# Three reorderings in a two-mixture kernel: a's sum behind the tile sums, other orders where the second mixture begins, other last slots

## The chip, the core and the metric

The kernel runs on one core of one Trainium2 chip. A core has a matrix engine (TensorE, PE in the rows, with its weight loads as PEld), a vector engine (VectorE, DVE), an activation engine (ScalarE, ACT), a general engine (GpSimd, POOL) and SyncE (SP), which here only starts DMA transfers. Each engine works through its own list of instructions in order; semaphores hold one engine back until another has come far enough. PE writes its results to eight PSUM banks. The metric is device time in microseconds (us) of the whole program, less is better.

## What is computed

The reference has three parts: a small linear attention over 2304 tokens of width 512, a gated mixture without nonlinearity, and a mixture of four experts with ReLU.

```python
def _moe_ref(x, w1, w2, w3, w_out):
    a = x @ w1
    b = x @ w2
    h = a * b @ w3
    return (h @ w_out)

def _moe2_ref(x, domain_probs, w1, w2):
    p = domain_probs / (domain_probs.sum(-1, keepdims=True) + 1e-09)
    out = zeros
    for e in range(4):
        h = np.maximum(x @ w1[e], 0.0)
        out += p[:, e:e + 1] * (h @ w2[e])
    return out
```

All is float32. x is 2304 x 512; w1 and w2 of either mixture are 512 x 1024, w3 is 1024 x 1024.

## The kernel before

**Precision.** Every operand of a product is held as two fp32r parts, HI (made by ACT or POOL) and LO (operand minus HI, made by DVE or POOL). A product of two operands is three matmuls, on lines 1166, 1167 and 1168 (hi*hi, hi*lo, lo*hi, in `three`). PE is therefore seen as triples of these lines.

**Tiling.** The 2304 tokens are 6 blocks of 384, taken as 3 pairs (pb = 0, 1, 2). Both mixtures compute a 2 x 2 block result (C11, C12, C21, C22) with seven products in place of eight: A11·B11, S2·T2, A12·B21, S1·T1, S3·T3, A22·T4, S4·B22. A and S forms come from weights (tile uf, or uf_last for the last slice), and POOL makes them (`weight_sums` into the tile sums, `weight_form`, lines 360 to 380). B and T forms come from x (tiles xf0 to xf2, with xf_raw holding differences before their split, one tile for each pair), in the places where `form_hi` (ACT, 549), `form_lo` (DVE 874, POOL 398) and `t_form` (DVE 864, POOL 406) stand. Each product is two triples of matmuls of 384 columns. The X bank (two, by turns) gathers A11·B11, then S2·T2, S3·T3, A22·T4; the Y bank A12·B21, the Z bank S1·T1 and then S4·B22. Between them ACT copies the X bank (`snapshot`, line 552: 0 after A11, 1 after S2, 2 after S3), since a later product goes on top of it, and DVE adds a copy to another bank: `a_first`/`c11_part` (927, 974), `a_second`/`c12_part` (935, 968), `c22_part` (895).

**First mixture.** w3 and w_out are multiplied together beforehand. A unit n is a slice m of 128 of the 1024 columns for a pair of blocks; there are 24 (NM), the last six with slices 6 and 7 by turns. C11 and C12 are a, C21 and C22 are b. DVE multiplies them (`gate`, 912), ACT and DVE split the result into the tile g (560, 918), and `mix_out` on PE makes eight tiles of 128 x 384 (two blocks, four feature tiles) in a ring of three banks, O_BANK. DVE adds each tile into whole (`mix_add`, 944), which later is x for the second mixture. Tile t takes the bank of tile t - 3, so PE waits before tile 3 until `mix_add` has taken tile 0. PE's slot n (`mix_slot`) is A11(n), A22(n-1), S4(n-1), S2(n), A12(n), the eight tiles of n-1, S1(n), S3(n). DVE's slot n is c22 of n-1, gate, a_second, gate, two gate_lo, a_first(n), then the eight sums of `mix_add(n-1)` where n is over 3. `a_first` makes a of C11 of the unit that is now in the banks and frees the Y bank and snapshot 0 (semaphore c11_ready); the gate that reads it comes one slot later.

**Second mixture.** 48 units e (NE): 16 slices of 256 hidden columns, three pairs each. ReLU is taken as hT in hi (ACT, 603) and lo (DVE, 962). PE's `slot(e)` makes A11 of the next unit, then A22 and S4 of unit e (`behind`), S2 of the next, `project(e)` and A12, S1, S3 of the next. `project(e)` is six tiles (128 tokens x 512), each six matmuls of 512 columns, in the same ring of three banks; tiles 0 to 2 read C11 and C21 of hT, tiles 3 to 5 C22 and C12. DVE adds each tile, scaled by the expert's share, to acc (`add_out`, 1000 for the first slice, 1002 after). u2 holds the weights of `project` (POOL, `u2_rows`, 412 and 415, the first from the tile u_first). The last call, `slot(48, ahead=False)`, is only A22, S4 and `project(48)`. SP stores each of 18 tiles of acc as its last sum is done.

**The way from one to the other.** The x forms of the second mixture are made while the last units of the first are under way; the order of these steps on ACT, DVE and POOL is written out by hand between the slots. For pair 1 these are `form_hi(4, ...)`, `form_lo(4, ...)`, `t_form(4, ...)`, for pair 2 the same with 5. PE waits for a form with f_ready.

## Time and profile before

| | us |
|---|---|
| runs, median of 3 (lowest, highest) | 1135.0 (1133.59, 1135.19) |
| profiled execution, its own time | 1133.92 |
| span of its instructions | 1131.8 |
| PE busy in the span | 1116.3 |
| DVE, POOL, ACT busy in the span | 696.3, 393.7, 318.5 |

The profiled execution is an ordinary run, between the lowest and the highest of the three; 2.1 us of it lie outside the span of its instructions. The clock that TensorE was granted is at its upper level (2.4 GHz) in all 40 slices of the page. PE counts as busy nearly all the time, so what can be saved without less work is in the few places where a row of PE shows an idle time before it or starts later than the spacing of its neighbours.

### The profile page before, as it was taken

Reading aid. Unit: us, or ns where it says so; the run is one execution under the profiler, and the core shown is the slowest. Engines: PE = TensorE matmul, PEld = TensorE weight load, DVE = VectorE, ACT = ScalarE, POOL = GpSimd, SP = SyncE. Lnnn points to the kernel's source line nnn. Section 1 sums busy time; section 2 is a strip of 40 time slices with the busy share of each in tenths; the row PEclk is TensorE's granted clock in tenths of the full one; section 3 lists DMA queues with packets and bytes.
Section 4 is the critical chain, followed back from the end, with each engine's and each line's share of the span. In section 5 each row is a group of like instructions: output and inputs, shape, how many; then the busy total and the mean of one; then the engine's idle time right before and its main releaser. Section 6 shows DMA issues by size and latency. Waiting matters only on the chain.

```text
span 1131.8 us, 16686 instructions
## 1 busy us (share of the span) xinstructions
PE 1116.3 (99%) x6160; PEld 1018.1 (90%) x6160; DVE 696.3 (62%) x1085; ACT 318.5 (28%) x641; POOL 393.7 (35%) x509
## 2 busy tenths in 40 slices
PE   8999999999999999999999999999999999999998
PEld 7877999999999989889999899998899998899997
DVE  6779667676678875555555555555555555555555
ACT  5788621212214331122221122211122211222211
POOL 1582332344353843324223132341323422224210
PEclk9999999999999999999999999999999999999999
DMA  7840000000000101001000010010100101001012
GB/s 291 315 159 1 20 10 10 19 20 19 19 20 1 56 1 38 20 19 37 19 19 21 16 37 19 19 37 0 37 19 19 37 0 37 19 19 37 1 56 112
DMA packets 12604, 46.76 MB, mean 41 GB/s; under 512 B 1552, under 2 KB 1552, under 8 KB 11536
## 3 DMA queue, kind: packets, MB, share of 16 engines
q1 hardware_dynamic: 12560, 46.18, 11.6%
q8 instruction: 27, 0.44, 0.2%
q14 instruction: 17, 0.14, 0.0%
HBM read 41.46 MB, written 4.72 MB: 41 GB/s over the span
## 4 chain that ended last, share of the span: by engine, by line
PE 93%; DVE 3%; issue 1%; POOL 1%; ACT 1%; DMA 1%; SPq 0%; DVEq 0%; ACTq 0%
PE bank L1166 31%; PE bank L1167 30%; PE bank L1168 30%; PE bank L1210 1%; DVE whole L944 1%; PE bank L1236 1%; POOL qb L342 1%; DMA wout_raw<-in_moe_w_out 1%; PE bank L1223 1%; DVE qsum L831 0%; PE bank L1195 0%; DVE xf L874 0%; DVE xf_raw L864 0%; DVE acc L1000 0%; POOL qb L349 0%
## 5 line engine op out<-in xcount | busy, mean ns | idle before, releaser
L1166 PE MATMUL bank<-xf,uf 128*128 128x384 f32 x966 | 324.4, 336 | 5.8 <-issue 2.2
L1168 PE MATMUL bank<-xf,uf 128*128 128x384 f32 x966 | 323.4, 335 | 0.0
L1167 PE MATMUL bank<-xf,uf 128*128 128x384 f32 x966 | 323.1, 334 | 0.0
L1002 DVE SCALAR_TENSOR_TENSOR acc<-bank,pg,acc 128x512 f32<-128x512 f32 x270 | 202.7, 751 | 169.5 <-PE bank L1168 169.4
L603 ACT ACTIVATE hT<-bank 128x384 fp32r<-128x384 f32 x192 | 94.2, 490 | 508.1 <-DVE bank L974 439.0
L1168 PE MATMUL bank<-u,hT 128*128 128x512 f32 x576 | 225.0, 391 | 0.0
L1167 PE MATMUL bank<-u,hT 128*128 128x512 f32 x576 | 224.9, 391 | 0.0
L1166 PE MATMUL bank<-u,hT 128*128 128x512 f32 x576 | 224.2, 389 | 0.2 <-issue 0.2
L1166 PEld LDWEIGHTS bank<-xf,uf 128*128 128x128 f32 x966 | 181.3, 188 | 11.1 <-issue 5.9
L1167 PEld LDWEIGHTS bank<-xf,uf 128*128 128x128 f32 x966 | 181.4, 188 | 1.8
L1168 PEld LDWEIGHTS bank<-xf,uf 128*128 128x128 f32 x966 | 181.3, 188 | 0.0
L552 ACT ACTIVATE snap<-bank 128x384 f32<-128x384 f32 x216 | 105.9, 491 | 227.4 <-PE bank L1168 227.4
L962 DVE SCALAR_TENSOR_TENSOR hT<-bank,hT 128x384 fp32r<-128x384 f32 x192 | 107.1, 558 | 99.0 <-ACT hT L603 94.4
L378 POOL TENSOR_SCALAR uf<-stage 128x256 fp32r<-128x256 f32 x69 | 29.5, 428 | 386.0 <-PE bank L1168 385.9
L1168 PEld LDWEIGHTS bank<-u,hT 128*128 128x128 f32 x576 | 108.1, 188 | 22.6
L1166 PEld LDWEIGHTS bank<-u,hT 128*128 128x128 f32 x576 | 108.2, 188 | 22.3 <-issue 0.5
L1167 PEld LDWEIGHTS bank<-u,hT 128*128 128x128 f32 x576 | 108.1, 188 | 21.6
L895 DVE TENSOR_TENSOR bank<-bank,snap 128x384 f32<-128x384 f32 x72 | 40.8, 566 | 79.3 <-ACT snap L552 76.8
L944 DVE TENSOR_TENSOR whole<-bank,whole 128x384 f32<-128x384 f32 x168 | 85.7, 554 | 0.2 <-PE bank L1168 0.2
L380 POOL TENSOR_TENSOR uf<-sums,uf 128x256 fp32r<-128x256 f32 x92 | 68.0, 740 | 7.7
L378 POOL TENSOR_SCALAR uf<-sums 128x256 fp32r<-128x256 f32 x92 | 38.3, 416 | 58.2 <-PE bank L1168 58.2
L1166 PE MATMUL bank<-g,wf 128*128 128x384 f32 x168 | 58.1, 346 | 0.0
(106 smaller groups left out, 1186.3 us busy)
## 6 DMA issues: line engine op xcount, KB each, us to landing
stage<-in_exp_w SPq DMA_DIRECT2D x16, 512.0 KB, 3.3
u_raw<-in_exp_w SPq DMA_DIRECT2D x15, 512.0 KB, 3.3
kT<-in_k SPq DMA_DIRECT2D x4, 1152.0 KB, 8.3
qb<-in_q SPq DMA_DIRECT2D x6, 768.0 KB, 6.9
out<-acc SPq DMA_DIRECT2D x18, 256.0 KB, 2.0
vb<-in_v SPq DMA_DIRECT2D x4, 1024.0 KB, 5.7
stage<-in_moe_w SPq DMA_DIRECT2D x8, 512.0 KB, 3.3
stage<-in_moe_w3t SPq DMA_DIRECT2D x4, 512.0 KB, 3.4
```

What stands on the lines that cost most here:

```text
L342: nc.gpsimd.tensor_tensor(raw, raw, qmax[i % 2][:].unsqueeze(2).broadcast_to((P, TT * H, D)), ALU.subtract).then_inc(q_shifted, 1)
L378: nc.gpsimd.tensor_scalar(to[:, form, HI], of, 1.0, 0.0, ALU.mult, ALU.add).then_inc(pool_hi, 1)
L380: nc.gpsimd.tensor_tensor(to[:, form, LO], of, to[:, form, HI].bitcast(F32), ALU.subtract).then_inc(form_ready[form], 1)
L552: nc.scalar.activation(snap[:, i, :], ps[:, 0:TB], ACT.Copy).then_inc(snapped[i], 1)
L603: nc.scalar.activation(hT[:, HI, j, th, :], ps[:, 0:TB], ACT.Relu).then_inc(hi_done[blk], 1)
L895: nc.vector.tensor_tensor(W_BANK[:, 0:TB], Z_BANK[:, 0:TB], snap[:, 2, :], ALU.add).then_inc(c22_ready, 1)
L944: nc.vector.tensor_tensor(to, O_BANK[(MIX_TILES * n + t) % TT][:, 0:TB], to, ALU.add).then_inc(mix_added, 1)
L962: nc.vector.scalar_tensor_tensor(hT[:, LO, j, th, :], ps[:, 0:TB], 0.0, hT[:, HI, j, th, :].bitcast(F32), ALU.max, ALU.subtract).then_inc( ...
L1002: nc.vector.scalar_tensor_tensor(acc[:, tile, :], O_BANK[t % TT], scale, acc[:, tile, :], ALU.mult, ALU.add).then_inc(acc_added, 1)
L1166: nc.tensor.matmul(ps, w_hi_, x_hi_, start=start, stop=False, skip_group_check=onto)
L1167: nc.tensor.matmul(ps, w_hi_, x_lo_, start=False, stop=False, skip_group_check=onto)
L1168: return nc.tensor.matmul(ps, w_lo_, x_hi_, start=False, stop=stop, skip_group_check=onto)
```

## The change

It has three parts, and no instruction of an engine that computes is added or taken away.

1. **a's sum behind the tile sums.** In DVE's `mix_slot`, `a_first(n)` stands behind `mix_add(n-1)` instead of ahead of it, in the 20 slots where both are there.
2. **Where the second mixture begins.** On DVE, `mix_c22(23)`, the c22 sum of the first mixture's last unit, moves ahead of `t_form(4, T4)` (the argument `added` keeps `mix_slot` from making it again). ACT makes `form_hi(4, T4)` behind the seven steps of `slot_begin(1)` and two forms of pair 2. DVE takes the third tile of the first `project` before `form_lo(4, T3)`, and `form_lo(5, T2)` goes behind `begin_c(1)` and `form_lo(4, T4)`.
3. **Last slots.** PE's last full slot and the one behind it are written as `last_slots`: tiles 0 to 2 of `project(47)` come before S3, A12, S1 and A22 of the last unit, tiles 3 to 5 behind them, then S4 and `project(48)`. ACT and DVE have orders that go with it. ACT's copy of C22 waits for all tiles of `project(47)`, and S1 on PE waits for the lo part of C12 of unit 47.

On DVE, around the end of the first mixture's slot 23. The row of whole_57 is `mix_add`, a_sb from bank is `a_first` (L927, now L935), xf_raw_53 is `t_form(4, T1)`, then T2 and T4, and the sum into bank is c22 (L895, now L903). Before:

```order
L918 TENSOR_TENSOR g<-bank,g 128x384 x2
L927 TENSOR_TENSOR a_sb<-bank,snap 128x384
L944 TENSOR_TENSOR whole_57<-bank,whole_57 128x384 x8
L864 TENSOR_TENSOR xf_raw_53<-whole_56 128x768
L864 TENSOR_TENSOR xf_raw_53<-whole_56,xf_raw_53 128x768 x2
L895 TENSOR_TENSOR bank<-bank,snap 128x384
```

and after:

```order
L926 TENSOR_TENSOR g<-bank,g 128x384 x2
L952 TENSOR_TENSOR whole_57<-bank,whole_57 128x384 x8
L935 TENSOR_TENSOR a_sb<-bank,snap 128x384
L872 TENSOR_TENSOR xf_raw_53<-whole_56 128x768
L872 TENSOR_TENSOR xf_raw_53<-whole_56,xf_raw_53 128x768
L903 TENSOR_TENSOR bank<-bank,snap 128x384
L872 TENSOR_TENSOR xf_raw_53<-whole_56,xf_raw_53 128x768
```

The sum of a has changed places with the eight tile sums, and c22 with the last of three differences.

On DVE, in and behind the first `project`. acc rows are tiles of `add_out(1)`, xf_50 is `form_lo(4, T3)` and later `form_lo(4, T4)`, xf_51 is `form_lo(5, T2)`, L974 (L983) and the row behind it are `begin_c(1)`. Before:

```order
L1000 TENSOR_SCALAR acc<-bank,pg 128x512 x2
L874 TENSOR_TENSOR xf_50<-xf_raw_53,xf_50 128x768
L1000 TENSOR_SCALAR acc<-bank,pg 128x512
L864 TENSOR_TENSOR xf_raw_54<-whole_57,xf_raw_54 128x768
L1000 TENSOR_SCALAR acc<-bank,pg 128x512
L864 TENSOR_TENSOR xf_raw_54<-whole_57,xf_raw_54 128x768
L1000 TENSOR_SCALAR acc<-bank,pg 128x512 x2
L874 TENSOR_TENSOR xf_51<-xf_raw_54,xf_51 128x768
L974 TENSOR_TENSOR bank<-bank,snap 128x384
L962 SCALAR_TENSOR_TENSOR hT<-bank,hT 128x384
L874 TENSOR_TENSOR xf_50<-xf_raw_53,xf_50 128x768
L895 TENSOR_TENSOR bank<-bank,snap 128x384
```

and after:

```order
L1009 TENSOR_SCALAR acc<-bank,pg 128x512 x3
L882 TENSOR_TENSOR xf_50<-xf_raw_53,xf_50 128x768
L1009 TENSOR_SCALAR acc<-bank,pg 128x512
L872 TENSOR_TENSOR xf_raw_54<-whole_57,xf_raw_54 128x768
L1009 TENSOR_SCALAR acc<-bank,pg 128x512
L872 TENSOR_TENSOR xf_raw_54<-whole_57,xf_raw_54 128x768
L1009 TENSOR_SCALAR acc<-bank,pg 128x512
L983 TENSOR_TENSOR bank<-bank,snap 128x384
L971 SCALAR_TENSOR_TENSOR hT<-bank,hT 128x384
L882 TENSOR_TENSOR xf_50<-xf_raw_53,xf_50 128x768
L882 TENSOR_TENSOR xf_51<-xf_raw_54,xf_51 128x768
L903 TENSOR_TENSOR bank<-bank,snap 128x384
```

Three tiles are taken before the first form, and `form_lo(5, T2)` now stands between `form_lo(4, T4)` and c22 of unit 2.

On DVE at the end of the program, from the tiles of `project(47)` (acc) on; L895 (L903) is c22 of the last unit, L968 (L977) its c12. Before:

```order
L1002 SCALAR_TENSOR_TENSOR acc<-bank,pg,acc 128x512 x6
L974 TENSOR_TENSOR bank<-bank,snap 128x384
L962 SCALAR_TENSOR_TENSOR hT<-bank,hT 128x384
L895 TENSOR_TENSOR bank<-bank,snap 128x384
L962 SCALAR_TENSOR_TENSOR hT<-bank,hT 128x384 x2
L968 TENSOR_TENSOR bank<-bank,snap 128x384
L962 SCALAR_TENSOR_TENSOR hT<-bank,hT 128x384
L1002 SCALAR_TENSOR_TENSOR acc<-bank,pg,acc 128x512 x6
```

and after:

```order
L1011 SCALAR_TENSOR_TENSOR acc<-bank,pg,acc 128x512 x3
L983 TENSOR_TENSOR bank<-bank,snap 128x384
L971 SCALAR_TENSOR_TENSOR hT<-bank,hT 128x384
L903 TENSOR_TENSOR bank<-bank,snap 128x384
L971 SCALAR_TENSOR_TENSOR hT<-bank,hT 128x384
L1011 SCALAR_TENSOR_TENSOR acc<-bank,pg,acc 128x512 x3
L971 SCALAR_TENSOR_TENSOR hT<-bank,hT 128x384
L977 TENSOR_TENSOR bank<-bank,snap 128x384
L971 SCALAR_TENSOR_TENSOR hT<-bank,hT 128x384
L1011 SCALAR_TENSOR_TENSOR acc<-bank,pg,acc 128x512 x6
```

C11, c22 and C21 of the last unit now lie between the two halves of the tiles of `project(47)`.

The diff, without the parts that only drop the argument `ahead`:

```diff
@@ -767,10 +765,10 @@
             form_hi(4, T1)
             form_hi(4, T3)
             relu_c11(0)
-            form_hi(4, T4)
             slot_begin(1, 1)
             form_hi(5, B11)
             form_hi(5, B21)
+            form_hi(4, T4)
             form_hi(5, T1)
             form_hi(5, T2)
             relu_c11(1)
@@ -784,9 +782,19 @@
             with act.Fori(1, NG // 2 - 1) as gp:
                 for s in range(1, 2 * NPB + 1):
                     slot(gp * (2 * NPB) + s, s % 2)
-            for s in range(1, 2 * NPB):
+            for s in range(1, 2 * NPB - 1):
                 slot(NE - 2 * NPB + s, s % 2)
-            slot_begin(NE, 0, ahead=False)
+            slot_begin(NE - 1, 1)
+            act.wait_ge(prod[S3], NM + NE)
+            snapshot(2, X_BANK[1])
+            relu_c11(NE - 1)
+            act.wait_ge(prod[A22], NM + NE)
+            relu_hi(C21, 1, 0, X_BANK[1])
+            act.wait_ge(c22_ready, NM + NE)
+            act.wait_ge(out_ready, (NE - 1) * PAIR_TILES)
+            relu_hi(C22, 1, 1, W_BANK)
+            act.wait_ge(c12_ready, NM + NE)
+            relu_hi(C12, 0, 1, Z_BANK)
 
         @block.vector
         def _(dve):
@@ -943,18 +951,19 @@
                     to = whole[pb][:, t // KD, t % KD, :]
                     nc.vector.tensor_tensor(to, O_BANK[(MIX_TILES * n + t) % TT][:, 0:TB], to, ALU.add).then_inc(mix_added, 1)
 
-            def mix_slot(n, ahead=True):
-
-                mix_c22(n - 1)
+            def mix_slot(n, ahead=True, added=False):
+
+                if not added:
+                    mix_c22(n - 1)
                 gate(n - 1, 0)
                 a_second(n - 1)
                 gate(n - 1, 1)
                 gate_lo(n - 1, 0)
                 gate_lo(n - 1, 1)
+                if n > NPB:
+                    mix_add(n - 1)
                 if ahead:
                     a_first(n)
-                if n > NPB:
-                    mix_add(n - 1)
 
             def relu_lo(blk, j, th, ps, e):
 
@@ -1114,8 +1123,9 @@
             mix_slot(NM - 1)
             t_form(4, T1)
             t_form(4, T2)
+            mix_c22(NM - 1)
             t_form(4, T4)
-            mix_slot(NM, ahead=False)
+            mix_slot(NM, ahead=False, added=True)
             nc.vector.memset(token[:, 0:1], 0.0).then_inc(acc_added, O0)
             form_lo(4, T2)
             begin_c(0)
@@ -1123,16 +1133,16 @@
             dve.wait_ge(pchain, 4)
             finish_c(1, 1)
             t_form(5, T1)
-            add_out(1, 0, 0, True, 0, 2)
+            add_out(1, 0, 0, True, 0, 3)
             form_lo(4, T3)
-            add_out(1, 0, 0, True, 2, 3)
+            add_out(1, 0, 0, True, 3, 4)
             t_form(5, T2)
-            add_out(1, 0, 0, True, 3, 4)
+            add_out(1, 0, 0, True, 4, 5)
             t_form(5, T4)
-            add_out(1, 0, 0, True, 4, 6)
-            form_lo(5, T2)
+            add_out(1, 0, 0, True, 5, 6)
             begin_c(1)
             form_lo(4, T4)
+            form_lo(5, T2)
             finish_c(2, 0)
             t_form(5, T3)
             add_out(2, 1, 0, True, 0, 2)
@@ -1152,12 +1162,22 @@
                     finish_c(e, s % 2)
                     add_out(e, (s - 1) % NPB, gp, False)
                     begin_c(e)
-            for s in range(1, 2 * NPB + 1):
+            for s in range(1, 2 * NPB - 1):
                 e = NE - 2 * NPB + s
                 finish_c(e, s % 2)
                 add_out(e, (s - 1) % NPB, NG // 2 - 1, False)
-                if s < 2 * NPB:
-                    begin_c(e)
+                begin_c(e)
+            finish_c(NE - 1, 1)
+            add_out(NE - 1, NPB - 2, NG // 2 - 1, False, 0, TT)
+            begin_c(NE - 1)
+            c22_part(NM + NE)
+            relu_lo(C21, 1, 0, X_BANK[1], NE)
+            add_out(NE - 1, NPB - 2, NG // 2 - 1, False, TT)
+            relu_lo(C22, 1, 1, W_BANK, NE)
+            dve.wait_ge(snapped[1], NM + NE)
+            c12_part(NM + NE)
+            relu_lo(C12, 0, 1, Z_BANK, NE)
+            add_out(NE, NPB - 1, NG // 2 - 1, False)
 
         @block.tensor
         def _(pe):
@@ -1344,9 +1364,9 @@
                     pe.wait_ge(form_ready[form], gi + KF + 1)
                 pe.wait_ge(f_ready[pb][of], 2)
 
-            def project(e):
-
-                for t in range(PAIR_TILES):
+            def project(e, t0=0, t1=PAIR_TILES):
+
+                for t in range(t0, t1):
                     th, col = t // TT, (t % TT) * P
                     if t == 0:
                         pe.wait_ge(lo_done[C11], e)
+                product(uf, A12, B21, pb, Y_BANK, True)
+                operands(gi, pb, S1, T1)
+                product(uf, S1, T1, pb, Z_BANK, True)
+                operands(gi, pb, S3, T3)
+                pe.wait_ge(snapped[1], n + 1)
+                product(uf, S3, T3, pb, now, False)
+
+            def last_slots():
+
+                n, e, gi, pb, now = NM + NE - 1, NE - 1, NG - 1, NPB - 1, X_BANK[1]
+                operands(gi, pb, A11, B11)
+                product(uf, A11, B11, pb, now, True)
+                behind(n, gi, pb - 1, X_BANK[0])
+                operands(gi, pb, S2, T2)
+                pe.wait_ge(snapped[0], n + 1)
+                product(uf, S2, T2, pb, now, False)
+                project(e, 0, TT)
+                operands(gi, pb, S3, T3)
+                pe.wait_ge(snapped[1], n + 1)
+                product(uf, S3, T3, pb, now, False)
+                operands(gi, pb, A12, B21)
+                product(uf, A12, B21, pb, Y_BANK, True)
+                pe.wait_ge(lo_done[C12], e)
+                operands(gi, pb, S1, T1)
+                product(uf, S1, T1, pb, Z_BANK, True)
+                operands(gi, pb, A22, T4)
+                pe.wait_ge(snapped[2], n + 1)
+                product(uf, A22, T4, pb, now, False)
+                project(e, TT)
+                operands(gi, pb, S4, B22)
+                pe.wait_ge(c22_ready, n + 1)
+                product(uf, S4, B22, pb, Z_BANK, False)
+                project(NE)
 
             pe.wait_ge(warm_zeroed, 1)
             for _ in range(WARM):
@@ -1505,9 +1549,9 @@
             with pe.Fori(0, NG // 2 - 1) as gp:
                 for s in range(1, 2 * NPB + 1):
                     slot(gp * (2 * NPB) + s, gp * 2 + s // NPB, s % NPB, s % 2)
-            for s in range(1, 2 * NPB):
+            for s in range(1, 2 * NPB - 1):
                 slot(NE - 2 * NPB + s, NG - 2 + s // NPB, s % NPB, s % 2)
-            slot(NE, NG, 0, 0, ahead=False)
+            last_slots()
 
 
```

## Rows read from the trace of the kernel before

**Rows 1.** The page, busy time and share of the span of each engine.
```profile
PE 1116.3 (99%) x6160; PEld 1018.1 (90%) x6160; DVE 696.3 (62%) x1085; ACT 318.5 (28%) x641; POOL 393.7 (35%) x509
```

**Rows 2.** Groups by line: weight loads of mix_out; busy, mean ns | idle before, releasers.
```profile
L1166 PEld LDWEIGHTS bank<-g,wf 128*128 128x128 f32 x168 | 31.5, 187 | 4.4 <-DVE whole L944 3.4
```

**Rows 3.** Timeline of a steady slot: start, length, engine, line [idle before <-releaser].
```profile
216.14 0.33 PE L1168 MATMUL bank<-g,wf 128*128 128x384 f32 x1
216.33 0.55 DVE L927 TENSOR_TENSOR a_sb<-bank,snap 128x384 f32<-128x384 f32 x1
216.80 1.48 DVE L944 TENSOR_TENSOR whole<-bank,whole 128x384 f32<-128x384 f32 x3
217.18 0.34 PE L1168 MATMUL bank<-g,wf 128*128 128x384 f32 x1
217.40 0.45 PE L1166 MATMUL bank<-g,wf 128*128 128x384 f32 x1
217.68 0.34 PE L1167 MATMUL bank<-g,wf 128*128 128x384 f32 x1
...
223.43 0.49 ACT L552 ACTIVATE snap<-bank 128x384 f32<-128x384 f32 x1 [0.55 <-PE bank L1168]
```

**Rows 4.** Timeline: tile 3 in slot 4 and in slot 23, first and last of 20.
```profile
147.79 0.44 PE L1166 MATMUL bank<-g,wf 128*128 128x384 f32 x1
...
368.34 0.45 PE L1166 MATMUL bank<-g,wf 128*128 128x384 f32 x1
```

**Rows 5.** Timeline of slot 19: POOL's form A12 of the last slice, and its first product.
```profile
318.35 0.74 POOL L380 TENSOR_TENSOR uf_last<-stage,uf_last 128x256 fp32r<-128x256 f32 x1
319.16 0.43 PE L1166 MATMUL bank<-xf,uf_last 128*128 128x384 f32 x1
```

**Rows 6.** Timeline: c22 and S4 of units 22 and 23; 373.93 is `t_form(4, T4)`.
```profile
362.73 0.56 DVE L895 TENSOR_TENSOR bank<-bank,snap 128x384 f32<-128x384 f32 x1
363.62 0.33 PE L1166 MATMUL bank<-xf,uf 128*128 128x384 f32 x1
...
373.93 1.27 DVE L864 TENSOR_TENSOR xf_raw<-whole,xf_raw 128x768 f32<-128x768 f32 x1
375.13 0.55 DVE L895 TENSOR_TENSOR bank<-bank,snap 128x384 f32<-128x384 f32 x1
375.74 0.45 PE L1166 MATMUL bank<-xf,uf_last 128*128 128x384 f32 x1 [0.33 <-DVE bank L895]
```

**Rows 7.** Timeline: first slot of the second mixture, copies, forms and products.
```profile
385.22 1.05 POOL L412 TENSOR_SCALAR u<-u_first 128x1024 fp32r<-128x1024 f32 x1 [3.53 <-DMA u_first<-in_exp_w]
386.31 0.95 DVE L874 TENSOR_TENSOR xf<-xf_raw,xf 128x768 fp32r<-128x768 f32 x1
386.96 0.44 PE L1166 MATMUL bank<-xf,uf 128*128 128x384 f32 x1 [0.52 <-ACT snap L552]
387.17 0.56 DVE L895 TENSOR_TENSOR bank<-bank,snap 128x384 f32<-128x384 f32 x1
```

**Rows 8.** Line 415 (lo part of u2): ns least/median/most, first and last start.
```profile
L415 POOL TENSOR_TENSOR u<-u_raw,u x15: 2391/2393/2401, 432.7 to 1084.0; 128x1024 fp32r<-128x1024 f32 x15
L415 POOL TENSOR_TENSOR u<-u_first,u x1: 3167/3167/3167, 386.4 to 386.4; 128x1024 fp32r<-128x1024 f32 x1
```

**Rows 9.** Timeline: first project, DVE's forms behind it, and A22 of unit 2.
```profile
393.85 2.63 DVE L874 TENSOR_TENSOR xf<-xf_raw,xf 128x768 fp32r<-128x768 f32 x1
...
400.77 0.94 DVE L874 TENSOR_TENSOR xf<-xf_raw,xf 128x768 fp32r<-128x768 f32 x1
...
403.23 0.95 DVE L874 TENSOR_TENSOR xf<-xf_raw,xf 128x768 fp32r<-128x768 f32 x1
...
404.23 0.45 PE L1166 MATMUL bank<-xf,uf 128*128 128x384 f32 x1 [1.20 <-DVE xf L874]
```

**Rows 10.** Timeline of the last slot: A22, then the first matmul of project(48).
```profile
1117.62 0.41 PE L1166 MATMUL bank<-xf,uf 128*128 128x384 f32 x1 [0.67 <-ACT snap L552]
...
1120.12 0.47 PE L1166 MATMUL bank<-u,hT 128*128 128x512 f32 x1 [0.18 <-issue]
```

35 lines of the change are left out of this document (12 added, 23 removed).

## The prediction

> **What bounds the kernel now.** I read the page first: PE is busy for 99% of the span [rows 1], so only time in which PE stands or starts late can be won. Next the groups by line, for idle time in front of PE's operations, and then the timeline at each such place. Two measures are wanted. In a run without waits six matmuls of 384 columns take 217.18 - 216.14 = 1.04 us, so 0.173 each, while a row lasts 0.33: the idle time that a row names is 0.16 short of the start that was lost. And the matmul behind a delayed one comes 0.28 later in place of 0.173 [rows 3], a restart of 0.11. A wait thus costs its row's idle + 0.16 + 0.11. There are three places.
>
> *Steady slots of the first mixture.* Tile 3 starts at 217.40 where the spacing wanted 217.35, and pays the restart: 0.16 in all. It waits for the bank that the first tile sum empties. The matmuls of tile 0 end at 216.14 + 0.33 = 216.47, but DVE is then making the sum of a (216.33) and starts the tile sums at 216.80 [rows 3]. The same wait comes back in slots 4 to 23, 20 times with slot 19 in a weaker form, first at 147.79 and last at 368.34 [rows 4]; the weight loads before these tiles stood idle for 4.4 us, 3.4 of it for this releaser [rows 2]. 20 x 0.16 = **3.2 us**.
>
> *Where the second mixture begins.* S4 of unit 23 waits for c22, 0.33 + 0.27 = 0.60 [rows 6]. A22 of unit 1 waits for a copy by ACT, 0.52 + 0.27 = 0.79 [rows 7]. A22 of unit 2 waits for `form_lo(4, T4)`, 1.20 + 0.27 = 1.47 [rows 9]. Together **2.86 us**.
>
> *The last slot.* A22 has to wait for the copy of the product right before it, 0.67 + 0.27 = 0.94, and `project(48)` for the hT parts made of A22, 0.18 + 0.27 = 0.45 [rows 10]. Together **1.39 us**.
>
> All waits that the change aims at are 3.2 + 2.86 + 1.39 = 7.45 us.
>
> **Part 1, the sum of a.** With nothing ahead of them the tile sums start at about 216.50. A sum takes 0.5 (1.48 for three [rows 3]), so tile 0's bank is free at 217.05, and PE wants it at 217.35: 0.3 in hand. PE makes a tile in 3 x 0.173 = 0.52 and DVE needs 0.5, so this stays so up to tile 7. Its last matmul starts at 217.35 + 14 x 0.173 = 219.8; the sum is done at about 220.7, and a's sum behind it at about 221.2. The first to need that is ACT's next snapshot at 223.43 [rows 3]: 2.2 us of cover. What is queued behind it on DVE, c22 of the next slot, waits for ACT anyway. So 0.16 goes in each slot. In slot 19 it is given back: A12 starts at 319.16, right when POOL's form for it ends, 318.35 + 0.74 = 319.09 [rows 5], and POOL got its data by a transfer that was let go in slot 18, before that slot's tile 3. What PE saves there it waits here: 0.15. In slot 23 the forms and c22 stand behind the tile sums on DVE, and now behind a's sum too, one DVE step of 0.47 (216.80 - 216.33). c22 was done at 362.73 + 0.56 = 363.29 for an S4 at 363.62 [rows 6]. The sums themselves move forward with the tiles by slot 22's 0.2, so c22 comes 0.25 later while PE wants S4 0.2 earlier: it is late by about 0.15, with the restart 0.3. **Part 1: 3.2 - 0.15 - 0.3 = 2.75.**
>
> **Part 2, the second mixture's start.** *c22 of unit 23.* It gets rid of `t_form(4, T4)` ahead of it, 1.2 us (373.93 to 375.13 [rows 6]); a's sum costs 0.47 back. It starts about 0.7 earlier than 375.13, and S4 is free: 0.60 saved. The difference T4 that now follows is wanted by ACT much later.
>
> *A22 of unit 1.* With `form_hi(4, T4)` out of ACT's way the copy is done in time and A22 starts 0.68 earlier, at 386.28. But the next to wait is S4, for the c22 that DVE starts at 387.17 [rows 7] and ends at 387.73; S4 would be wanted at 386.28 + 1.04 = 387.32. That DVE step is behind `form_lo(4, T1)` (386.31), whose place doesn't change: 0.41 plus latency and restart, 0.6, are paid back. It gets worse by POOL. POOL's lo step of u2 lasted 3.17 here and 2.39 in 15 others [rows 8]; it began at 386.4, inside DVE's form of 0.95 [rows 7], and was longer by what was left of that. The other way round, a DVE form of this size lasted 2.63 at 393.85 [rows 9]. So one holds the other up. PE and DVE now arrive some 0.7 earlier and POOL's chain, which hangs on weights and a transfer, only 0.2: DVE's form would begin while POOL still makes the hi step (385.22 + 1.05 [rows 7]) and lose up to 0.4. I take 1.0 paid back, 0.6 if DVE isn't held.
>
> The Trainium skill says this as a rule (SBUF — State Buffer, "Who interferes with whom"): the two engines share a port pair, and the second to issue is blocked until the first is through. The two long rows agree with it. By that rule the 0.4 is lost, by a slowing that hits POOL alone it isn't, and the sum would be 0.4 better.
>
> *A22 of unit 2.* `form_lo(4, T4)` ended at 403.23 + 0.95 = 404.18. It no longer has `form_lo(5, T2)` (400.77) ahead of it, 0.9, and the tiles of `project(1)` that DVE's list is paced by start 0.5 to 0.9 earlier; it is done at 402.2 to 402.9. PE, without its wait, and with its own earlier start, wants A22 at about 402.87 - 0.5 to 0.9 less a small wait in `project` that goes, 401.7 to 402.0. So 0.5 to 0.9 stay, with the restart about 0.8; the rest of DVE's list (c22 of unit 2 is now behind `form_lo(5, T2)`) takes 0.2 more: 1.0 paid back. **Part 2: 2.86 - 1.0 - 1.0 = 0.86.** Bounds: 2.86 if nothing is late behind, -1.0 if POOL holds DVE at both forms as at 393.85 (1.7 each time, of which PE feels about half).
>
> **Part 3, the last slots.** S3 of the last unit is followed by A12 and S1, 2.08 us, before A22 needs its copy: covered. C11 and C21 are made under three tiles of `project(47)`; C22 and C12 under S4 and three tiles of `project(48)`, over 4 us (three tiles are 18 matmuls of 512 columns) for a chain of two DVE steps and one ACT step, some 1.7. The new wait of ACT for all tiles of `project(47)` is behind tiles that PE has finished by then; S1's for C12 likewise. The new waits on PE each have at least 1 us of cover. **Part 3: 1.39**, at worst 0.45 less. The final chain (last tile, its sum, its store) is the same.
>
> **Sum.** 2.75 + 0.86 + 1.39 = 5.0. The profiled execution took 1133.92: 1128.9. Against the median of the runs, 1135.0, it would be 1130.0; the four times lie within 1.6 us of each other, so I name the middle, **1129.4**.
>
> **Rivals.**
> - *Nothing is paid back* (slots 19 and 23 and the forms are ready): 7.4 saved, 1127.0 from the same base, 1126.5 from the profiled execution. Against it speak POOL's 319.09 and the fixed place of `form_lo(4, T1)`; chance 0.12.
> - *The start of the second mixture gains nothing or loses up to 1 us* because DVE's and POOL's forms hold each other up: 2.75 + 1.39 - 0.9 = 3.2 saved, 1131.2. The 2.63 row speaks for it; chance 0.16.
> - *Tile 3 still waits*: the sum of a was not what was late but the way from tile 0 through DVE to PE. Then the 20 waits stay and a's sum still delays c22: 5.0 - 2.9 = 2.1 saved, 1132.3. Against it: DVE's row begins 0.33 after tile 0's matmuls end. Chance 0.07. This is also the case in which the change doesn't do what it says.
> - *Slower*: the tile sums and then a's sum come too late for the snapshot. The cover is 2.2 and, as S2 stands two products behind A11, about 3.1 until PE feels it. If a tile sum took 1.0 in place of 0.5, since POOL holds it up, the eight were 4 us late and each of 20 slots lost 0.9: 18 - 5 = 13 us more, 1147. Against it: three sums in 1.48. Chance 0.02.
>
> **How the numbers follow.** My forecast, 4.0 to 6.3 saved, has 0.63. A measurement of this kernel can tell 0.2%, 2.3 us, from no change. Faster by more: nearly all of the forecast and of the first two rivals, 0.92; within: most of the third rival and the tail of the second, 0.06; slower 0.02. The range takes in the first rival and most of the second: 1126.6 to 1131.7.
>
> **What would show it.** In the steady slots: matmuls of tile 3 at 0.173 spacing, a slot of 11.44 in place of 11.60, DVE waiting for PE before the tile sums, and no idle before the weight loads of mix_out. In slot 19: A12 waiting longer for POOL. In slot 23: a wait of S4 for c22. In the first slots of the second mixture: S4 of unit 1 waiting for c22, A22 of unit 2 still for a form, with less. In the last slots: no idle on PE. The prediction is wrong if tile 3 still starts late, or if a wait of over 1 us that the rows of before don't show turns up where the second mixture begins.

## The result: 1132.9 us, two of five microseconds, and the profile after

| | us |
|---|---|
| kernel before, median of 20 runs (lowest, highest) | 1134.97 (1133.3, 1136.49) |
| changed kernel, median of 20 runs (lowest, highest) | 1132.88 (1131.08, 1134.85) |
| ratio, 95% interval | 0.9981 (0.9974 to 0.9988) |
| profiled execution of the changed kernel, its own time, span | 1131.29, 1129.2 |

The change makes the kernel 2.1 us faster. The forecast was 1129.4, 5 us faster, with a range up to 1131.7, and was wrong. Runs of one and the same kernel lie up to 3.8 us apart here, and they go with the clock that TensorE was granted (the eight runs of the changed kernel at a mean clock of 1.000 took 1131.1 to 1131.8, the twelve at 0.998 or less 1132.7 to 1134.9); differences of a microsecond are therefore read below from the trace, stretch by stretch, and the medians stand beside them.

The page of the changed kernel, its engines, and from the groups by line the weight loads of `mix_out` (busy, mean ns | idle before them), which answer to [rows 1, 2]. In the changed kernel's numbering `three` is L1186 to L1188, `a_first` L935, `mix_add` L952, c22 L903, `t_form` L872, `form_lo` L882, `c11_part` L983:

```profile
PE 1113.6 (99%) x6160; PEld 1020.4 (90%) x6160; DVE 700.0 (62%) x1085; ACT 318.2 (28%) x641; POOL 392.9 (35%) x509
...
L1186 PEld LDWEIGHTS bank<-g,wf 128*128 128x128 f32 x168 | 31.5, 188 | 0.0
```

The 4.4 us of idle time before these loads are gone. The timeline of a steady slot shows how (start, length, engine, line; tile 0 starts at 214.55):

```profile
215.34 2.58 DVE L952 TENSOR_TENSOR whole<-bank,whole 128x384 f32<-128x384 f32 x5 [0.17 <-PE bank L1188]
215.94 0.34 PE L1188 MATMUL bank<-g,wf 128*128 128x384 f32 x1
216.11 0.34 PE L1186 MATMUL bank<-g,wf 128*128 128x384 f32 x1
```

The tile sums now wait for TensorE instead of the sum of a, and tile 3 follows at 216.11, 0.17 after its neighbour; before it was 217.40 - 217.18 = 0.22 [rows 3]. So part 1 does in the slots what it says. For the whole kernel I took the start of the first output matmul of each slot (tile 0 of `mix_out` or of `project`) and made stretches of them. A row of this table is the time from one to the next; the prediction's terms are put into the same stretches:

| stretch | before | after | difference | predicted |
|---|---|---|---|---|
| output of slot 3 to output of slot 22 (134.28 to 352.31 after) | 220.28 | 218.03 | -2.25 | -2.7 |
| to output of slot 23 | 11.71 | 12.08 | +0.37 | +0.1 |
| to output of slot 24, the last of the first mixture | 12.23 | 13.24 | **+1.01** | -0.8 |
| to `project(1)` | 11.24 | 12.58 | **+1.34** | +0.2 |
| to `project(2)` | 17.25 | 15.96 | -1.29 | -0.5 |
| to `project(3)` | 15.69 | 15.66 | -0.03 | 0 |
| `project(41)` to the last matmul | 115.77 | 114.50 | -1.27 | -1.4 |
| sum, with what lies between | 993.42 | 991.31 | -2.1 | -5.0 |

(The last row takes in the unchanged 589.25 us from `project(3)` to `project(41)`.) One sign of where the gain went: the changed kernel was 2.4 us ahead at slot 23 (364.39 against 366.74, of which 0.5 lies ahead of slot 3, where both kernels have the same code), and 26 us later `project(1)` starts at 390.21 in both traces. The loss is at two places. First slot 23, in the changed kernel; `[1.34 <-DVE bank L903]` is TensorE's idle time in front of S4 of unit 23 and what ended it:

```profile
369.13 0.42 POOL L378 TENSOR_SCALAR uf<-stage 128x256 fp32r<-128x256 f32 x1
369.23 0.55 DVE L935 TENSOR_TENSOR a_sb<-bank,snap 128x384 f32<-128x384 f32 x1
369.63 0.74 POOL L380 TENSOR_TENSOR uf<-stage,uf 128x256 fp32r<-128x256 f32 x1
369.70 1.48 DVE L872 TENSOR_TENSOR xf_raw<-whole 128x768 f32<-128x768 f32 x1
370.32 2.55 POOL L398 TENSOR_TENSOR xf<-whole,xf 128x768 fp32r<-128x768 f32 x1
371.31 2.38 DVE L872 TENSOR_TENSOR xf_raw<-whole,xf_raw 128x768 f32<-128x768 f32 x1
373.62 0.55 DVE L903 TENSOR_TENSOR bank<-bank,snap 128x384 f32<-128x384 f32 x1
374.23 0.45 PE L1186 MATMUL bank<-xf,uf_last 128*128 128x384 f32 x1 [1.34 <-DVE bank L903]
```

And the same engines in the kernel before, where c22 and S4 are in [rows 6]:

```profile
371.75 0.95 DVE L864 TENSOR_TENSOR xf_raw<-whole 128x768 f32<-128x768 f32 x1
371.80 1.18 POOL L378 TENSOR_SCALAR uf<-stage 128x256 fp32r<-128x256 f32 x1
372.84 2.37 DVE L864 TENSOR_TENSOR xf_raw<-whole,xf_raw 128x768 f32<-128x768 f32 x2
373.06 1.34 POOL L380 TENSOR_TENSOR uf<-stage,uf 128x256 fp32r<-128x256 f32 x1
374.35 2.55 POOL L398 TENSOR_TENSOR xf<-whole,xf 128x768 fp32r<-128x768 f32 x1
```

These are the same instructions. Before, VectorE's T1 starts at 371.75, 0.05 ahead of GpSimd's step, takes 0.95, and GpSimd's 0.42 becomes 1.18; T2 again is first, and GpSimd's 0.74 becomes 1.34; the form B21 (L398) comes when T1 and T2 are over. After, T1 stands behind the sum of a and starts 0.07 *behind* GpSimd's L380: T1 is the one that takes 1.48. By that GpSimd gets to B21 (370.32) ahead of T2 (371.31), and T2 takes 2.38. Both lengths follow from one number: GpSimd's L380 is over at 370.37 and T1 at 371.18, B21 is over at 372.87 and T2 at 373.69, 0.81 and 0.82 behind it. Counted from each trace's own output of slot 23, T1 starts 5.01 before and 5.31 after, T2 6.1 and 6.92, c22 8.39 and 9.23. The prediction had c22 at 7.7.

Second, unit 1 of the second mixture, in the changed kernel ([rows 7, 8] before):

```profile
382.52 1.05 POOL L412 TENSOR_SCALAR u<-u_first 128x1024 fp32r<-128x1024 f32 x1 [3.45 <-DMA u_first<-in_exp_w]
382.61 1.76 DVE L882 TENSOR_TENSOR xf<-xf_raw,xf 128x768 fp32r<-128x768 f32 x1
383.65 2.96 POOL L415 TENSOR_TENSOR u<-u_first,u 128x1024 fp32r<-128x1024 f32 x1
384.88 0.49 ACT L603 ACTIVATE hT<-bank 128x384 fp32r<-128x384 f32 x1 [5.34 <-DVE bank L983]
385.81 0.45 PE L1186 MATMUL bank<-xf,uf 128*128 128x384 f32 x1 [0.60 <-ACT snap L552]
385.88 1.55 DVE L882 TENSOR_TENSOR xf<-xf_raw,xf 128x768 fp32r<-128x768 f32 x1
387.36 0.55 DVE L903 TENSOR_TENSOR bank<-bank,snap 128x384 f32<-128x384 f32 x1
388.06 0.41 PE L1186 MATMUL bank<-xf,uf 128*128 128x384 f32 x1 [0.93 <-DVE bank L903]
```

`form_lo(4, T2)` starts inside GpSimd's hi step of u2 and takes 1.76 in place of 0.95. c11 stands behind it on VectorE, ACT's hT part waits for c11 (384.88), the copy for A22 stands behind that on ACT, and A22 idles 0.60. `form_lo(4, T1)` starts inside the lo step and takes 1.55; c22 stands behind it and S4 idles 0.93.

### The profile page after: what moved, and what is told of

Its sections match the earlier page's. It is cut to its first block, busy times and chain, and to the rows that moved or that the text cites. A ratio compares the mean times of both kernels' runs of the same rounds, so it can differ in the third digit from the quotient of the medians.

```text
span 1129.2 us, 16689 instructions
## 1 busy us (share of the span) xinstructions
PE 1113.6 (99%) x6160; PEld 1020.4 (90%) x6160; DVE 700.0 (62%) x1085; ACT 318.2 (28%) x641; POOL 392.9 (35%) x509
## 4 chain that ended last, share of the span: by engine, by line
PE 93%; DVE 3%; POOL 1%; issue 1%; ACT 1%; DMA 0%; SPq 0%; DVEq 0%; ACTq 0%
PE bank L1186 31%; PE bank L1188 30%; PE bank L1187 30%; PE bank L1230 1%; DVE whole L952 1%; PE bank L1256 1%; POOL qb L342 1%; PE bank L1243 1%; DVE qsum L839 0%; DMA wout_raw<-in_moe_w_out 0%; PE bank L1215 0%; DVE xf_raw L872 0%; POOL qb L349 0%; DVE xf L882 0%; DVE kneg L817 0%
## 5 line engine op out<-in xcount | busy, mean ns | idle before, releaser
L1186 PE MATMUL bank<-xf,uf 128*128 128x384 f32 x966 | 324.6, 336 | 5.1 <-issue 2.2
L1188 PE MATMUL bank<-xf,uf 128*128 128x384 f32 x966 | 323.4, 335 | 0.0
L1188 PE MATMUL bank<-u,hT 128*128 128x512 f32 x576 | 225.1, 391 | 0.0
L1186 PE MATMUL bank<-u,hT 128*128 128x512 f32 x576 | 224.0, 389 | 0.0
L1186 PEld LDWEIGHTS bank<-xf,uf 128*128 128x128 f32 x966 | 181.3, 188 | 10.9 <-issue 6.5
L1188 PEld LDWEIGHTS bank<-xf,uf 128*128 128x128 f32 x966 | 181.3, 188 | 0.0
L378 POOL TENSOR_SCALAR uf<-stage 128x256 fp32r<-128x256 f32 x69 | 28.6, 415 | 386.0 <-PE bank L1188 385.9
L1188 PEld LDWEIGHTS bank<-u,hT 128*128 128x128 f32 x576 | 108.1, 188 | 22.6
L1186 PEld LDWEIGHTS bank<-u,hT 128*128 128x128 f32 x576 | 108.2, 188 | 21.4
L952 DVE TENSOR_TENSOR whole<-bank,whole 128x384 f32<-128x384 f32 x168 | 87.1, 556 | 3.8 <-PE bank L1188 3.8
L903 DVE TENSOR_TENSOR bank<-bank,snap 128x384 f32<-128x384 f32 x72 | 40.7, 565 | 70.9 <-ACT snap L552 68.3
L380 POOL TENSOR_TENSOR uf<-sums,uf 128x256 fp32r<-128x256 f32 x92 | 67.8, 736 | 7.7
L378 POOL TENSOR_SCALAR uf<-sums 128x256 fp32r<-128x256 f32 x92 | 39.5, 429 | 57.8 <-PE bank L1188 57.8
L1186 PE MATMUL bank<-g,wf 128*128 128x384 f32 x168 | 56.4, 335 | 0.0
```

Source lines behind the costliest of these rows:

```text
L378: nc.gpsimd.tensor_scalar(to[:, form, HI], of, 1.0, 0.0, ALU.mult, ALU.add).then_inc(pool_hi, 1)
L380: nc.gpsimd.tensor_tensor(to[:, form, LO], of, to[:, form, HI].bitcast(F32), ALU.subtract).then_inc(form_ready[form], 1)
L903: nc.vector.tensor_tensor(W_BANK[:, 0:TB], Z_BANK[:, 0:TB], snap[:, 2, :], ALU.add).then_inc(c22_ready, 1)
L952: nc.vector.tensor_tensor(to, O_BANK[(MIX_TILES * n + t) % TT][:, 0:TB], to, ALU.add).then_inc(mix_added, 1)
L1186: nc.tensor.matmul(ps, w_hi_, x_hi_, start=start, stop=False, skip_group_check=onto)
L1188: return nc.tensor.matmul(ps, w_lo_, x_hi_, start=False, stop=stop, skip_group_check=onto)
```

## The experiments

Two theories. **L**, for hold-up: VectorE operations with both inputs in SBUF (the forms and differences of 128 x 768) and GpSimd's steps hold each other up, whichever starts first goes on; part 1 moved VectorE's steps behind GpSimd's, so that steps ahead of one TensorE waits for take up to 2.4 us more. **O**, for orders: part 2's orders themselves cost what was lost, hold-up or not. The traces show how L works. In the traces of the 14 kernels VectorE began a form or a difference 191 times while a GpSimd step had more than 0.06 us to go, and each time it ended 0.80 to 0.87 us after that GpSimd step, however long the two had lain side by side, in up to 2.80 us; the other 579 took 0.94 to 0.96. So such a step gets next to nothing done until GpSimd's is over; it is not slowed but held. Held steps of GpSimd behave alike: the lo forms of 128 x 768 (1.85 alone) end 1.70 to 1.72 after the VectorE step that they met.

"Sum" below is the time of a trace from the output of slot 3 to the last matmul, against 993.42 before and 991.31 after.

| kernel | median of runs | ratio to before, 95% | sum |
|---|---|---|---|
| part 1 alone | 1136.74 | 1.0014 (1.0005 to 1.0024) | 995.7 |
| part 2 alone | 1135.85 | 1.0008 (0.9997 to 1.002) | 992.5 |
| part 3 alone | 1133.41 | 0.9992 (0.998 to 1.0005) | 991.7 |
| parts 1 and 3 | 1136.07 | 1.0004 (0.9992 to 1.0015) | 994.6 |
| changed kernel, B21 late | 1131.18 | 0.9968 (0.9955 to 0.9981) | 989.9 |
| part 1 alone, B21 late | 1134.58 | 1.0003 (0.9991 to 1.0014) | 993.1 |
| changed kernel, c22 ahead of T2 | 1132.66 | 0.9975 (0.9964 to 0.9986) | 990.9 |
| reworked row | 1129.89 | 0.9953 (0.9939 to 0.9968) | 989.7 |
| reworked row, B21 late | 1130.53 | 0.9956 (0.9942 to 0.997) | 989.1 |
| ... and first add ahead | 1129.72 | 0.996 (0.9947 to 0.9974) | 988.1 |
| ... and form T4 ahead | 1128.75 | 0.9944 (0.993 to 0.9958) | 988.2 |
| ... and c11 ahead of it | 1127.02 | 0.994 (0.9926 to 0.9955) | 987.0 |

### The parts apart

Each kernel has one part of the diff and the code of before for the rest.

Part 1 alone:

```diff
-                if ahead:
-                    a_first(n)
                 if n > NPB:
                     mix_add(n - 1)
+                if ahead:
+                    a_first(n)
```

> Part 1 of the change alone: a's sum behind the tile sums, all else as before. In the changed kernel the steady slots gave 2.8 us by the trace, and the start of the second mixture took 1.5 back. Theory L (VectorE and GpSimd hold each other up: a's sum makes VectorE's three differences after slot 23 start later, and one of them then falls behind GpSimd's long form of B21): the sum c22 of unit 23 still stands behind all three differences, so S4 of unit 23 waits 2 to 3 us in place of 0.6, and the kernel gains 0 to 1.2 us (ratio 0.999 to 1.000). Theory O (the orders of part 2 are at fault, not the shift by a's sum): S4 of unit 23 waits about 1.1 and the kernel keeps 2.2 us or more (ratio 0.998).

Part 2 alone, the orders of ACT and VectorE where the second mixture begins (its core; the rest is as in the diff of the change):

```diff
+            mix_c22(NM - 1)
             t_form(4, T4)
-            mix_slot(NM, ahead=False)
+            mix_slot(NM, ahead=False, added=True)
...
-            form_lo(5, T2)
             begin_c(1)
             form_lo(4, T4)
+            form_lo(5, T2)
```

> Part 2 of the change alone: the other orders where the second mixture begins. Theory L: without the shift by a's sum the differences T1 and T2 come as early as in the kernel before, so c22 of unit 23 is in time (S4 waits under 0.2 in place of 0.6) and A22 of unit 2 waits under 0.7 in place of 1.4: 0.5 to 1.5 us gained (ratio 0.9987 to 0.9996). Theory O: the start of the second mixture loses 1 us or more (ratio 1.001).

Part 3 alone:

```diff
-            for s in range(1, 2 * NPB):
+            for s in range(1, 2 * NPB - 1):
                 slot(NE - 2 * NPB + s, NG - 2 + s // NPB, s % NPB, s % 2)
-            slot(NE, NG, 0, 0, ahead=False)
+            last_slots()
```

> Part 3 of the change alone: the last slots. Both theories: TensorE has no wait in the last two slots, 1.3 us gained (ratio 0.9988); nothing else differs from the kernel before.

Part 3 is as predicted: the last stretch is 114.50 in place of 115.77. Part 2 alone takes the wait for c22 of unit 23 away, as the prediction said, and runs into one of 0.52 for g at the next output:

```profile
375.44 1.84 POOL L398 TENSOR_TENSOR xf<-whole,xf 128x768 fp32r<-128x768 f32 x1
375.50 2.59 DVE L864 TENSOR_TENSOR xf_raw<-whole,xf_raw 128x768 f32<-128x768 f32 x1
...
380.14 0.44 PE L1168 MATMUL bank<-g,wf_last 128*128 128x384 f32 x1 [0.52 <-DVE g L918]
```

T1 and T2 are short here (0.95 and 0.96), but T4, which now stands ahead of the gate, starts 0.06 behind GpSimd's form B21 and takes 2.59. So the 0.60 saved at c22 is lost again at the output, and the stretch is 12.30 in place of 12.23, with no shift by a's sum: this part of the loss is the new order and the hold-up together. In all, part 2's trace is 1.0 shorter and its median 0.9 longer, above the range that L gave; that is no effect that the runs can tell.

Part 3's trace is shorter by 0.65 more in the stretch to `project(2)`, whose code it has from before. There `form_lo(4, T3)` began ahead of GpSimd's second form (395.04 against 395.19) and took 1.01; in the trace of before it began 0.02 behind it (393.85 against 393.83) and took 2.63. So one and the same code can fall either way in two executions.

Part 1 alone has its 2.3 us in the steady slots and is still *slower* than before, by more than L allowed. In its trace TensorE idles 2.42 us in front of S4 of unit 23, and something was there that no theory expected. Timeline, matmuls behind that wait, and busy time of each engine by stretch (PE, PEld, DVE, ACT, POOL, then the granted clock):

```profile
377.09 0.44 PE L1166 MATMUL bank<-xf,uf_last 128*128 128x384 f32 x1 [2.42 <-DVE bank L895]
...
378.08 0.52 PE L1167 MATMUL bank<-xf,uf_last 128*128 128x384 f32 x1
...
375.00:380.00 5.00, 2.91 (x11) 2.91 (x11) 3.37 (x6) 1.22 (x2) 4.67 (x8) 0.76 0.00 0
380.00:385.00 5.00, 5.00 (x27) 5.00 (x27) 3.44 (x8) 2.34 (x4) 0.71 (x1) 0.89 0.53 193
```

The granted clock fell from its upper level (2.4 GHz) to its lower one (1.2 GHz) for a short time: 11 matmuls start 0.32 apart where 0.173 is normal, 11 x 0.147 = 1.6 us. The stretch to the output of slot 24 is 15.75 in place of 12.23: 2.1 more in front of S4 (2.42 + 0.16 lost against 0.33 + 0.16 before) and 1.6 by the clock, less tile 3's 0.16.

The parts do not add up: in the sums +2.2, -1.0 and -1.7 make -0.5, the three together give -2.1. Part 2 takes c22 out from behind T4 and so halves a wait that part 1 makes.

### B21 later on GpSimd

GpSimd's `form_lo(4, B21)`, the 2.55 us that lay on T2, goes behind the four weight forms that follow it:

```diff
             weight_form(KF, A12)
-            form_lo(4, B21)
             for form in (S1, S3, A22, S4):
                 weight_form(KF, form)
+            form_lo(4, B21)
```

On the changed kernel:

> The changed kernel, with GpSimd's lo form of B21 for pair 1 (1.85 us, three operands in SBUF) made behind the weight forms S1, S3, A22 and S4 instead of ahead of them; there GpSimd stood idle for 3.5 us. Theory L: VectorE's second difference is held up by 0.7 at most, S4 of unit 23 waits under 0.5 in place of 1.5, and 1 us or more is gained on the changed kernel (ratio to before 0.997 to 0.9975). Theory O: S4 of unit 23 waits as long as in the changed kernel, no gain on it (ratio 0.998). Risk for both: GpSimd starts on u2 as soon as the last tile is made and now meets VectorE's forms T2 and T1 there.

```profile
371.28 1.50 DVE L872 TENSOR_TENSOR xf_raw<-whole 128x768 f32<-128x768 f32 x1
372.91 0.96 DVE L872 TENSOR_TENSOR xf_raw<-whole,xf_raw 128x768 f32<-128x768 f32 x1
...
384.48 2.38 POOL L415 TENSOR_TENSOR u<-u_first,u 128x1024 fp32r<-128x1024 f32 x1
385.00 2.69 DVE L882 TENSOR_TENSOR xf<-xf_raw,xf 128x768 fp32r<-128x768 f32 x1
...
388.30 0.41 PE L1186 MATMUL bank<-xf,uf 128*128 128x384 f32 x1 [2.06 <-DVE bank L903]
```

T2 takes 0.96 in place of 2.38, S4 of unit 23 loses 0.21 in place of 1.61, and the stretch to the output of slot 24 is 11.69 in place of 13.24: only the place of a GpSimd step was changed, on an engine that TensorE doesn't wait for there. That speaks for L, and against orders that cost something by themselves. The other half of the loss got worse: `form_lo(4, T2)` at 382.53 now comes ahead of GpSimd's hi step of u2 (382.79, 1.61 long), so the lo step starts 0.8 later, `form_lo(4, T1)` falls near its beginning and takes 2.69, and S4 of unit 1 idles 2.06.

On part 1 alone:

> Part 1 alone, with GpSimd's form B21 of pair 4 behind its four weight forms. Part 1 alone left TensorE idle 2.42 us in front of S4 of unit 23, and 11 matmuls behind it ran at a spacing of 0.32 instead of 0.173. Theory L: T1, T2 and T4 of pair 4 now take 1.5, 0.96 and 1.3 us, c22 ends 1.4 earlier, the idle time falls to 0.8 to 1.3 and with it the fall of the clock goes: the stretch from the output of slot 23 to that of slot 24 is 12.2 to 12.9 instead of 15.75. Time 1133.4 to 1134.6 beside part 1's 1136.74 and before's 1135: part 1 on its own then is a gain. Theory O (B21 is not what lengthens the differences): 1136 to 1137.5.

```profile
371.25 2.37 DVE L864 TENSOR_TENSOR xf_raw<-whole,xf_raw 128x768 f32<-128x768 f32 x2
...
374.15 0.45 PE L1166 MATMUL bank<-xf,uf_last 128*128 128x384 f32 x1 [1.31 <-DVE bank L895]
```

The idle time falls from 2.42 to 1.31, the clock stays at full speed in all stretches behind it, and the stretch is 13.06 in place of 15.75 (12.9 at most was expected): 2.7 us by the place of one GpSimd step, 1.1 of it hold-up and 1.6 the clock. The rest of the wait stays, since T4 (part 2) is still ahead of c22. The time, 1134.58, is 2.2 under part 1's and level with before's 1134.42; that is inside what L expected, but no gain over before can be told.

### Parts 1 and 3, and c22 ahead of T2

> The changed kernel without its part 2 (the orders at the start of the second mixture are those of before); parts 1 and 3 are in. Part 1 alone left TensorE idle 2.42 us in front of S4 of unit 23 and then ran at the lower clock for some us. Theory L (VectorE's a_first of unit 24 pushes the differences T1, T2, T4 of pair 4 behind GpSimd's form B21, and c22 of unit 23 comes after them): the same idle time of 2.3 to 2.6 us stands there again, whatever the tail does, and the tail gains 1.27 on its own; the stretch from the output of slot 23 to that of slot 24 is above 14 us, the last stretch 114.5. Time 1135.0 to 1135.9, that is part 1 alone (1136.74) less 1.27; if the clock fall does not come back, 1133.5 to 1134.2. Theory O (the orders of part 2 are themselves what eats the gain): without them the time is below that of the changed kernel, under 1131.5.

The code is the changed kernel's with part 2 taken back as above. It came out as L expected, 0.2 over its range: idle 2.42 again, the fall of the clock again, 15.76 for the stretch and 1136.07. So it is not part 2's orders by themselves that eat the gain; without them 3.2 us more are lost. Next, one VectorE step of the changed kernel moved:

```diff
             t_form(4, T1)
-            t_form(4, T2)
             mix_c22(NM - 1)
+            t_form(4, T2)
             t_form(4, T4)
```

> The changed kernel with one VectorE step moved: c22 of unit 23 right behind the difference T1 of pair 4, ahead of T2 (which GpSimd's form B21 holds at 2.38 us). Theory L: c22 starts near 371.3 and is done before TensorE asks; the idle time of 1.34 us in front of S4 of unit 23 goes. T2 then still lies beside GpSimd's B21 and ends no later than c22 does now, so the gate of unit 23 is where it was or 0.1 later, and the wait of 0.15 at the first output tile of unit 23 grows, since TensorE arrives 1.4 us earlier: it gets 0.8 to 1.4 us. So the gain is small: 1132.0 to 1133.0 beside the changed kernel's 1132.88. If only the place of c22 counts, 1131.4.

```profile
373.17 0.57 DVE L903 TENSOR_TENSOR bank<-bank,snap 128x384 f32<-128x384 f32 x1 [0.24 <-ACT snap L552]
378.59 0.44 PE L1186 MATMUL bank<-g,wf_last 128*128 128x384 f32 x1 [0.83 <-DVE g L926]
```

The time is inside the expected range (1132.66; 0.2 below the changed kernel's, which medians can't tell, 0.4 in the sum), one number was not right: c22 could not start where T1 ended, it waited for ACT's copy. The wait for c22 is gone, the gate behind T2 and T4 is late, and the output idles 0.83. The stretch is 12.48 in place of 13.24, of which the next one took back 0.46 (13.04 in place of 12.58), since `form_lo(4, T1)` there was held for 2.80 and S4 of unit 1 idled 2.17.

### The row reworked

What VectorE does for TensorE goes ahead of what GpSimd can hold up:

```diff
             form_lo(3, T3)
+            mix_c22(NM - 2)
             form_lo(3, T4)
-            mix_slot(NM - 1)
+            mix_slot(NM - 1, added=True)
             t_form(4, T1)
-            t_form(4, T2)
             mix_c22(NM - 1)
-            t_form(4, T4)
-            mix_slot(NM, ahead=False, added=True)
+            t_form(4, T2)
+            gate(NM - 1, 0)
+            t_form(4, T4)
+            a_second(NM - 1)
+            gate(NM - 1, 1)
+            gate_lo(NM - 1, 0)
+            gate_lo(NM - 1, 1)
+            mix_add(NM - 1)
...
+            c11_part(NM + 1)
             form_lo(4, T2)
-            begin_c(0)
-            form_lo(4, T1)
+            relu_lo(C11, 0, 0, Y_BANK, 1)
             dve.wait_ge(pchain, 4)
             finish_c(1, 1)
+            form_lo(4, T1)
```

> The changed kernel with VectorE's row reworked around GpSimd's forms: c22 of unit 22 ahead of the form T4 of pair 3; T1 of pair 4, c22 of unit 23, T2, the gate's first half, T4, the rest of the gate; then c11 of unit 25's forms first and form T1 of pair 4 behind the output's last step of unit 24, so that each step that TensorE waits for stands ahead of those that GpSimd holds up. Theory L: S4 of units 22 and 23 wait at most 0.1 each, the first output tile of unit 23 at most 0.3, A22 and S4 of the second mixture's first unit together at most 1 (they lost 2.06 in the changed kernel). Worth 1.5 to 3 us against the changed kernel: 1129.9 to 1131.4. Theory O, or a new wait of the same size somewhere behind (form T1 or T4 of pair 4 late for its own product): 1132.3 to 1133.5.

> As the kernel with VectorE's reworked row, and GpSimd's form B21 of pair 4 behind its four weight forms. Theory L: T2 and T4 take their short times (0.96 and 1.27 us), but GpSimd's two u2 steps come some 2 us later and lie beside VectorE's forms of pair 4, as they did when B21 alone was moved (S4 of the first unit then idled 2.06 us). With form T1 now behind the steps that TensorE waits for, that idle time is under 1. Time 1129.5 to 1131.0, the fastest of the four or level with the reworked row alone. If the hold-up is only passed on to another product: 1131.2 to 1132.5.

The first gives 1129.89. Unit 1's A22 and S4 don't wait any more (the stretch to `project(1)` is 10.52 in place of 12.58) and S4 of units 22 and 23 don't either. Two waits are left, one for the gate, where 0.3 at most was expected, and one for a tile bank:

```profile
378.78 0.44 PE L1193 MATMUL bank<-g,wf_last 128*128 128x384 f32 x1 [1.33 <-DVE g L926]
...
391.11 2.60 DVE L872 TENSOR_TENSOR xf_raw<-whole 128x768 f32<-128x768 f32 x1
...
394.43 0.50 PE L1193 MATMUL bank<-u,hT 128*128 128x512 f32 x1 [0.84 <-DVE acc L1009]
```

The difference T1 of pair 5, held up by a form on GpSimd for 2.60, stands ahead of the output's first add. With B21 late as well the first of the two falls to 0.72 and the second stays at 0.72, 0.6 less in the sum; the medians, 1129.89 and 1130.53, can't tell the two apart. The next three kernels each move the step that the last wait named. First c22 back behind T2, T4 ahead of the gate, and one add ahead of the difference:

```diff
             form_lo(4, T1)
+            add_out(1, 0, 0, True, 0, 1)
             t_form(5, T1)
-            add_out(1, 0, 0, True, 0, 3)
+            add_out(1, 0, 0, True, 1, 3)
```

> The kernel with the reworked row and B21 late, with two places changed: c22 of unit 23 stands behind T2 of pair 4 again and T4 ahead of the gate (as in the changed kernel; with B21 late these differences were short there, and the first output tile of unit 23 waited 0.02 instead of 0.89); and the difference T1 of pair 5, which GpSimd's form held for 2.60 us, stands behind the first add of the output instead of ahead of it, so that the output's fourth tile does not wait 0.89 for its bank. Theory L: both waits go, 0.6 to 0.7 and 0.8 to 0.9 us, and nothing comes for them: 1128.8 to 1129.4 beside that kernel's 1130.53. If the hold-up is again passed on: no better than 1130.3.

Both waits went. The stretches give 0.74 and 0.31 where 0.7 and 0.9 were expected, since A22 of unit 2 now waits 0.49 for `form_lo(4, T4)`, and the median is 1129.72, above the 1129.4 that was the upper end. Then that form ahead of the last add and of c11:

```diff
             t_form(5, T4)
+            form_lo(4, T4)
             add_out(1, 0, 0, True, 5, 6)
             begin_c(1)
-            form_lo(4, T4)
             form_lo(5, T2)
```

> The kernel with B21 late, the reworked row and the first add ahead of the difference T1 of pair 5, with one more step moved: VectorE's form T4 of pair 4 stands ahead of the last add of the output of unit 1 and of c11, and no longer behind them. There A22 of the next unit idled 0.49 us for it (lost 0.66 and 0.12) and S4 behind it lost 0.29. Theory L (each wait left is one VectorE step in a bad place of its row): both go, nothing comes for them, the stretch from the output of unit 1 to that of unit 2 falls from 16.64 to 15.5 to 15.8, and the time is 0.8 to 1.1 below that kernel's 1129.72: 1128.6 to 1128.9. If the add that now comes later holds a bank back: 1129.5 or more.

```profile
399.03 0.55 DVE L983 TENSOR_TENSOR bank<-bank,snap 128x384 f32<-128x384 f32 x1
...
399.62 0.49 ACT L603 ACTIVATE hT<-bank 128x384 fp32r<-128x384 f32 x1 [2.69 <-DVE bank L983]
400.00 0.87 ACT L552 ACTIVATE snap<-bank 128x384 f32<-128x384 f32 x2
...
400.63 0.41 PE L1194 MATMUL bank<-xf,uf 128*128 128x384 f32 x1 [0.38 <-ACT snap L552]
```

In the trace this is a miss: 16.65 in place of 16.64. c11 came later for the form, ACT's hT part waits for c11, and the two copies that A22 and c22 want are queued behind it on ACT. A wait of 0.49 for VectorE became one of 0.38 for ACT. That the median is 1.0 lower is not this step's doing; three of its five runs had a mean clock of 1.000, against one of five before. So c11 goes first and the last add goes behind c22 (the rest of `finish_c(2, 0)` follows as it was):

```diff
+            c11_part(NM + 2)
             form_lo(4, T4)
-            add_out(1, 0, 0, True, 5, 6)
-            begin_c(1)
             form_lo(5, T2)
-            finish_c(2, 0)
+            relu_lo(C11, 0, 0, Y_BANK, 2)
+            c22_part(NM + 2)
+            add_out(1, 0, 0, True, 5, 6)
```

> The last kernel with c11 of unit 2 ahead of form T4 of pair 4, and the last add of unit 1's output behind c22 of unit 2. There c11 had come 0.78 later for T4, ACT's hi part of C11 and the two copies that stand behind it in ACT's list came later too, and A22 of unit 2 idled 0.38 us for the copy in place of the form, S4 behind it 0.27 for c22: the stretch from output 1 to output 2 stayed at 16.65 us. Theory L: with c11 first the copies are in time (by about 400.0 and 399.4), T4 is done at 398.9, T2 of pair 5 at 399.8, c22 starts at about 400.5; both waits go and the stretch is 15.5 to 15.8, worth 0.8 to 1.1 us in the trace: 1127.4 to 1128.2 for the median beside 1128.75. If ACT or the bank of the sixth tile is late instead: the stretch stays over 16.3 and the time over 1128.4.

```profile
396.68 0.49 ACT L603 ACTIVATE hT<-bank 128x384 fp32r<-128x384 f32 x1 [1.16 <-DVE bank L983]
397.84 0.49 ACT L552 ACTIVATE snap<-bank 128x384 f32<-128x384 f32 x1 [0.67 <-PE bank L1202]
398.88 0.49 ACT L552 ACTIVATE snap<-bank 128x384 f32<-128x384 f32 x1 [0.55 <-PE bank L1202]
```

Both copies now wait for TensorE and not the other way round. The stretch is 15.50, the length that slots without a wait have. This kernel takes **1127.02 us** (1126.95 to 1128.9), ratio 0.994 (0.9926 to 0.9955): 5.9 us less than the changed kernel's median, in another session of runs, and 6.9 less than before's beside it. It was expected at 1127.4 to 1128.2, so 0.4 better than the best of that; the sum in its trace is 6.4 below before's. Four of its five runs had a mean clock of 1.000, three of the nine beside it: at that clock it took 1127.0 and before 1132.9 to 1134.0 (middle 1133.5), so 6.4 to 6.5 is the change and the rest of the 6.9 is the clock.

## Why the prediction was wrong, step by step

- **The way from tile 0 to tile 3** (part 1) was right: no gap in any steady slot, DVE waits for PE. The size was off. I took 0.16 for each slot from the row and its restart, so 11.44 for a slot; measured are 11.60 before and 11.465 after, 0.135. In 18 slots that is the 0.45 of the first stretch.
- **Slot 19** was right: A12 (316.77) starts when GpSimd's form for it is over (315.98 + 0.74 = 316.72), and the slot lasts 11.66 (306.27 to 317.93), 0.19 more than its neighbours, for the 0.15 that was predicted:

```profile
315.98 0.74 POOL L380 TENSOR_TENSOR uf_last<-stage,uf_last 128x256 fp32r<-128x256 f32 x1
316.77 0.45 PE L1186 MATMUL bank<-xf,uf_last 128*128 128x384 f32 x1
```

- **c22 of unit 22**, predicted 0.3 late: S4 lost 0.20 and 0.11. Right. In the same slot tile 3 still lost 0.3 in every kernel with part 1. The first tile sum starts 1.14 behind tile 0 there and 0.79 in the slots beside it, with VectorE waiting for TensorE; I have found no reason, and it stays open.
- **c22 of unit 23 "starts about 0.7 earlier than 375.13, and S4 is free"**: this is the step that failed. It subtracted the 1.2 us of T4 and added the 0.47 of a's sum, and took for T1 and T2 the durations that they had in the trace of before. But those rested on VectorE starting 0.05 ahead of GpSimd. With 0.3 us more ahead of T1 the order in which the two came changed, and the two steps ahead of c22 grew by 0.5 and 1.4. S4 lost 1.34 + 0.27 where it was to lose nothing: 1.6 of the missing 2.9 us. The same sentence of the sum had a second hole: it asked who wants T4 and not what stands behind it on VectorE. That is the gate, and in part 2 alone, where the shift by a's sum is missing, T4 was held and the saved 0.60 was lost at the output. The prediction knew the hold-up from the rows 2.63 and 3.17 and weighed it for the second mixture alone; the same two engines stood side by side in slot 23's rows, and L378 and L380 with 1.18 and 1.34 there, twice their usual 0.42 and 0.74, were the sign that a contest went on at that place.
- **A22 and S4 of unit 1**: the mechanism was right (c22 behind a form that u2's step holds), as the rival "hold each other up" had it; the terms were not. A22 was to be free of its 0.79 with `form_hi(4, T4)` out of ACT's way, and still lost 0.60 + 0.27, by the way round over c11 shown above; S4 was to lose 1.0 at most and lost 0.93 + 0.16 with 0.08 of restart, 1.2. Predicted +0.2, measured +1.34. In part 2 alone `form_lo(4, T2)` took its 0.95, A22 had no wait and S4 lost 0.58, which is the 0.6 that the prediction had for a form that isn't held: what it left out is that the form ahead of c11 can be held too. The rule of the Trainium skill that the prediction weighed (SBUF — State Buffer, "Who interferes with whom"), that the second to issue is blocked until the first is through, is borne out here, and in slot 23 for either order: before, GpSimd's rows are the long ones, after, VectorE's.
- **A22 of unit 2** was to keep a wait of 0.8 and kept none: 0.8 more than forecast, by an error in the other direction. `project(1)` starts at 390.21 in both traces, so their times can be read side by side. `form_lo(4, T4)` started at 403.23 before and starts at 401.54 now, 1.7 earlier, where the prediction counted the 0.9 of the form that left its way:

```profile
399.45 1.40 DVE L1000 TENSOR_SCALAR acc<-bank,pg 128x512 f32<-128x512 f32 x2
401.64 0.55 DVE L974 TENSOR_TENSOR bank<-bank,snap 128x384 f32<-128x384 f32 x1
...
399.30 0.74 DVE L1009 TENSOR_SCALAR acc<-bank,pg 128x512 f32<-128x512 f32 x1
399.96 0.55 DVE L983 TENSOR_TENSOR bank<-bank,snap 128x384 f32<-128x384 f32 x1
```

  Before (the first two rows) two adds and a form stood between the last difference and c11, now it is one add, since part 2 takes each add one place earlier. That add is the 0.7 that the prediction left out; TensorE comes at 402.61 and the form is in time. In part 2 alone, where `project(1)` starts at 391.38, A22 lost 0.3 and the stretch was 16.21, so most of this gain doesn't hang on what was lost ahead of `project(1)`. S4 behind it still loses 0.36 for c22.
- **Part 3**: 1.27 of 1.39, right. From 1111 us on no matmul of PE is delayed.
- **The range** took 1131.2 for the case of mutual hold-up in the second mixture. Its upper end would have held the result if that case had been allowed in slot 23 too. The rival nearest in number, tile 3 still waiting (1132.3), is the one that the rows exclude: its waits are gone. The chance of 0.92 for more than 0.2% was too high for the same reason: the result, 0.19% (0.12 to 0.26), lies on that bound.

## What to carry to other kernels

A duration in a trace is that of an instruction *and its neighbour on the other engine*: before you add up a VectorE row that stands beside GpSimd work, look whether the GpSimd rows next to it are longer than elsewhere; if they are, the two are in a contest, and a shift of 0.1 us can decide it the other way. How long a held form of this size lasts can be worked out from the traces here: it ends some 0.8 us after the GpSimd step that it met. What TensorE waits for belongs ahead of the steps that can be held up, and GpSimd's long steps beside VectorE's work that has slack; one and the same form took 0.95 us in one of these kernels and 2.69 in another. And when a wait is removed, ask for each engine's next queued item: one of the moves here only changed the name behind the arrow.

## What the hardware did that I had not expected

- **A wait of 2.42 us had a price beyond itself.** In the traces of part 1 alone and of parts 1 and 3 the granted clock fell to its lower level right behind it and 11 matmuls took 0.32 instead of 0.173 us, 1.6 us in all. Idle times of 2.06 and 2.17 us in two other kernels had no such fall behind them. Runs of part 1 alone never had a mean clock of 1.000, and their median was 2.2 us above the same kernel with B21 late, where the idle time was 1.31. Before the fall TensorE had stood idle for those 2.42 us; the clock rose again while the matmuls ran without a gap. The Trainium skill (TensorE: Matmul & The Clock Gate, Part 1) says that the throttled clock is the default and activity releases it, with which the trace agrees.
- **The same fall occurs earlier in some executions and not in others.** From 80 to 100 us, with the same 17.4 us of busy PE, the clock is 0.91 in the first of these rows (part 1 alone) and 1.00 in the second (changed kernel):

```profile
80.00:100.00 20.00, 17.36 (x188) 12.60 (x187) 17.70 (x24) 14.48 (x25) 11.96 (x9) 0.91 0.08 27
80.00:100.00 20.00, 17.36 (x196) 13.26 (x195) 18.07 (x24) 15.76 (x29) 11.59 (x9) 1.00 0.09 27
```

  Output 3 comes at 136.1 in the one and 134.28 in the other. That is code that no version touched, and it moves a time by 1.5 to 2 us; a change of this size is therefore better judged by stretches of the trace than by medians of a few runs, though a stretch in which the two engines contend differed by 0.65 between two executions of its code.
- **GpSimd's steps are stretched as easily as VectorE's**: the same weight form took 0.74 and 1.34, its hi part 0.42 and 1.18. `mix_add`, which reads PSUM and SBUF, took 0.55 to 0.56 in all 168 of its rows, beside GpSimd's steps or not, and the other sums from a bank took 0.54 to 0.57 beside them. The Trainium skill says so (SBUF — State Buffer, "Who interferes with whom"): a VectorE instruction with at most one SBUF input, outside the modes that use both ports, does not contend with GpSimd.
